# Diagonal blocks of 32 tokens for levels one to five, and another place for norm's last part

**Trace summary.** The page is one execution under the profiler, slowest core; times in us unless marked ns, Lnnn a source line. Parts: engine busy times, 40 slices in busy tenths (PEclk is TensorE's granted clock), DMA queues, the critical chain, the costliest instruction groups (busy, mean ns, idle before and its releaser), DMA issues. The chain is left out here.

```text
span 1498.6 us, 24426 instructions
## 1 busy us (share of the span) xinstructions
PE 1300.9 (87%) x7533; PEld 937.7 (63%) x7534; DVE 954.4 (64%) x1671; ACT 712.1 (48%) x1537; POOL 398.7 (27%) x491
## 2 busy tenths in 40 slices
PE   1368878889899899898898988999869999999997
PEld 0257766667677676676676666777554555555554
DVE  6899989889899888989998985611141222222221
ACT  4465577585676675767767756443200110011000
POOL 5325504415225144052351350000001111111111
PEclk9756789999999999999999999999958999999999
DMA  4702202212113022121130210000058330010000
GB/s 94 229 21 49 62 19 48 54 38 49 43 33 75 6 72 55 37 48 36 40 75 17 48 27 1 19 19 11 29 210 310 115 109 31 30 35 25 24 16 4
DMA packets 124733, 84.81 MB, mean 57 GB/s; under 512 B 86056, under 2 KB 118902, under 8 KB 124240
## 3 DMA queue, kind: packets, MB, share of 16 engines
q1 hardware_dynamic: 120656, 74.00, 17.6%
q0 software_dynamic: 3968, 9.45, 1.9%
HBM read 70.63 MB, written 10.81 MB: 54 GB/s over the span
## 5 line engine op out<-in xcount | busy, mean ns | idle before, releaser
L953 PE MATMUL ph<-xT,w_in_sb 128*128 128x256 f32 x1152 | 271.7, 386 | 8.9 <-DVE gT L1182 8.9
L938 PE MATMUL acc<-w_out_sb,gT 128*128 128x392 f32 x768 | 273.8, 500 | 0.0
L1132 DVE TENSOR_TENSOR feat<-feat,decay 96x768 f32<-96x768 f32 x224 | 225.3, 1044 | 42.3 <-PE sc L870 24.6
L953 PEld LDWEIGHTS ph<-xT,w_in_sb 128*128 128x128 f32 x1152 | 216.0, 193 | 44.6 <-DVE gT L1182 12.1
L376 POOL TENSOR_TENSOR scan<-total 128x252 f32<-128x252 f32 (+2 forms) x90 | 78.3, 870 | 551.5 <-ACT total L621 541.6
L1414 ACT ACTIVATE hid<-p 128x512 f32<-128x512 f32 x62 | 37.0, 597 | 354.9 <-PE pht L1466 251.0
L938 PEld LDWEIGHTS acc<-w_out_sb,gT 128*128 128x128 f32 x768 | 144.1, 193 | 85.6 <-issue 4.9
L1456 PE MATMUL p<-ring,xgT 128*128 x372 | 173.6, 604 | 4.6 <-issue 4.6
L1477 PE MATMUL po<-ring,hidT 128*128 x496 | 165.2, 486 | 0.7 <-DVE hidT L1603 0.7
L870 PEld LDWEIGHTS sc<-feat,mixed 96*128 96x128 f32 x960 | 130.5, 208 | 47.2 <-DVE attn L1138 21.3
L870 PE MATMUL sc<-feat,mixed 96*128 96x128 f32 x960 | 140.5, 299 | 22.1 <-DVE attn L1138 19.0
(11 more groups left out here) (178 smaller groups left out, 1959.8 us busy)
## 6 DMA issues: line engine op xcount, KB each, us to landing
ring<-in_moe_w SPq DMA_DIRECT2D x16, 1536.0 KB, 12.1
ra<-in_a_re SPq DMA_DIRECT2D x32, 144.0 KB, 2.9
ra<-in_a_im SPq DMA_DIRECT2D x32, 144.0 KB, 2.9
rq<-in_q SPq DMA_DIRECT2D x32, 144.0 KB, 2.9
rk<-in_k SPq DMA_DIRECT2D x32, 144.0 KB, 3.1
rows<-in_q SPq DMA_DIRECT2D x64, 72.0 KB, 2.2
rows<-in_k SPq DMA_DIRECT2D x64, 72.0 KB, 2.3
vt<-in_v SPq DMA_DIRECT2D x64, 72.0 KB, 2.3
```

What stands on the lines that cost most here:

```text
L938: mm = pe.matmul(acc[t][:, 0:DM + NE], gT[:, par, f2 * TP + t * P:f2 * TP + (t + 1) * P], w_out_sb[:, 2 * j + f2, :], start=(j == 0 and f2 ...
L953: mm = pe.matmul(ph[par][:, f2 * TP:(f2 + 1) * TP], w_in_sb[:, kk, (2 * j + f2) * P:(2 * j + f2 + 1) * P], xT[:, kk, p * TP:(p + 1) * TP], ...
L1132: nc.vector.tensor_mul(both, both, factor).then_inc(updated[hh], 1)
```

**Timings so far.**

- time, median of 3 (lowest to highest): 1494.5 us (1494.07 to 1495.59)
- the profiled execution: time, span: 1500.4 us, 1498.6 us
- its mean granted TensorE clock: 0.937
- PE busy: 1300.9 us, 87% of the span
- DVE busy: 954.4 us, 64%
- ACT busy: 712.1 us, 48%
- POOL busy: 398.7 us, 27%

**Computes.**

```python
# attention, for each batch and head (D = 48, S = 768)
scale = minimum(mag, 0.999) / (mag + 1e-06)          # mag = |a_re + i a_im|
for t in range(S):
    S_re, S_im = ar * S_re - ai * S_im + outer(k[t], v[t]), ar * S_im + ai * S_re
    y[t] = q[t] @ S_re
# dense:   x = softplus(x @ w_in) @ w_out            (384 -> 2048 -> 384)
# experts: e = argmax(x @ w_gate + bias); out = gate * (relu(x @ w1[e]) @ w2[e])
```

**Patch.** Scores of levels one to five lie within diagonal blocks of 32 tokens. The product of a chunk becomes four products of 32 by 32, each written to its own 32 partitions, so that a head pair's scores fill 96 elements a partition where they filled 384; the masks and the masked copies shrink with them, and go into a buffer `near`. VectorE makes the diagonal of `near` by one product. ScalarE's `spread` copies the blocks of `near` into `attn`, which starts as zeros, once level five is done. The turned scores of `cross` go to a buffer of their own. Norm's part 2 is cut into `n2` and `n3`, which now run behind levels one and two of the next unit, and `diag` runs at the end of a unit. The order of the loads in a unit is changed, ScalarE's `squares`, `offset` and `x5` stand later, and the masks are made on VectorE, at the start, from numbers that GpSimd writes.

```diff
-ACT_SLOT = ("w0 p2a p2b w1 soft x1 squares w2 p3a p3b w3 soft double w4 p4a p4b soft r0 r1 x3 diag w5 pre p5a p5b r2 r3 soft "
-            "root w6 b6a b6b soft w7 q0 q1 b7a b7b x5 q2 q3 k0 k1 w8 k2 k3 p1a p1b keys0 keys1 keys2 keys3 soft offset "
-            "cross0 cross1 tot y0 y1")
+ACT_SLOT = ("w0 p2a p2b w1 soft x1 w2 p3a p3b squares w3 soft double w4 p4a p4b soft r0 r1 x3 w5 pre p5a p5b r2 r3 soft "
+            "root w6 b6a b6b spread soft w7 q0 q1 b7a b7b q2 q3 k0 k1 offset w8 k2 k3 x5 p1a p1b keys0 keys1 keys2 keys3 soft "
             "cross0 cross1 tot y0 y1")
-DVE_SLOT = ("1a 1b P1a P1b m1 soft diag 2a 2b P2a P2b m2 soft 3a 3b P3a P3b m3 soft n0 4a 4b P4a P4b m4 soft apply "
-            "5a 5b P5a P5b m5 soft featq featk 6a 6b m6 7a 7b m7 soft n1 c1 c2 c3 c4 c5 state0 state1 n2")
+DVE_SLOT = ("1a 1b P1a P1b m1 soft n2 2a 2b P2a P2b m2 soft n3 3a 3b P3a P3b m3 soft n0 4a 4b P4a P4b m4 soft apply "
+            "5a 5b P5a P5b m5 soft featq featk 6a 6b m6 7a 7b m7 soft n1 c1 c2 c3 c4 c5 diag state0 state1")
...
-                till(norm_step, base + 1)
+            if part == 3:
+                till(norm_step, base - 1)
                 ops.scalar_tensor_tensor(out=work[:, :], in0=work[:, :], scalar=2.0, in1=inv[:, :],
                                          op0=ALU.add, op1=ALU.mult).then_inc(norm_step, 1)
...
                     if third:
                         load_a(*third)
-                        load_qk(*third)
+                    if u > 0:
+                        place_y(b, u - 1)
                     if not is_last(b, u):
                         load_v(*following(b, u))
                     if third:
-                        load_rows(*third)
-                    if u > 0:
-                        place_y(b, u - 1)
+                        load_qk(*third)
                     for i in range(GU):
                         if ends_piece(b, u, i) is not None:
                             store_piece((b - 1) * PB + ends_piece(b, u, i))
+                    if third:
+                        load_rows(*third)
...
-                for h in range(NH):
-                    for c in range(NC):
-                        x = h * NC + c
-                        act.activation(attn[u % 2][:, h, c * C:(c + 1) * C], ident[:, :], ACT.Copy,
-                                       scale=same[:, x:x + 1]).then_inc(same_put, 1)
+                for blk in range(C // BLK):
+                    mine = slice(blk * BLK, (blk + 1) * BLK)
+                    copy = act.activation(
+                        attn[u % 2][mine, :, :].rearrange("p h (c x) -> p h c x", c=NC)[:, :, :, blk * BLK:(blk + 1) * BLK],
+                        near[u % 2][mine, :, :].rearrange("p h (c x) -> p h c x", c=NC), ACT.Copy)
+                copy.then_inc(spreaded, 1)
...
                     for c in range(NC):
-                        mm = pe.matmul(view(sc[hh], c * (C // 2), [[HS // 2, 2], [1, C // 2]]), mixed[:, hh, c * C:(c + 1) * C],
-                                       view(f, base + c * C + w, [[3 * HS - w, 2], [2 * w, C // (2 * w)], [1, w]]),
-                                       start=True, stop=True)
+                        for blk in range(C // BLK):
+                            t0 = c * C + blk * BLK
+                            o = sc[hh][blk * BLK:(blk + 1) * BLK, :]
+                            o = bass.AP(o.tensor, o.offset + c * (BLK // 2), [list(o.ap[0]), [NR // 2, 2], [1, BLK // 2]])
+                            mm = pe.matmul(o, mixed[:, hh, t0:t0 + BLK],
+                                           view(f, base + t0 + w, [[3 * HS - w, 2], [2 * w, BLK // (2 * w)], [1, w]]),
+                                           start=True, stop=True)
                     mm.then_inc(scored[hh], 1)
...
                     dve.wait_ge(same_ready, g + 1)
+                    wait(dve, spreaded, g - 1)
+                    nc.vector.tensor_mul(view(near[u % 2], 0, [[BLK, NH * NC], [1, BLK]]),
+                                         view(near_one, 0, [[0, NH * NC], [1, BLK]]),
+                                         view(same, 0, [[1, NH * NC], [0, BLK]])).then_inc(same_put, 1)
...
-                nb = HS // (2 * w)
+                nb = NR // (2 * w)
                 nc.vector.copy_predicated(
-                    view(attn[u % 2], hh * 2 * HS + w, [[HS - w, 2], [2 * w, nb], [1, w]]),
-                    view(masks, (j - 1) * HS, [[HS // 2, 2], [w, nb], [1, w]]).bitcast(I32),
-                    view(sc[hh], 0, [[HS // 2, 2], [w, nb], [1, w]])).then_inc(used[hh], 1)
+                    view(near[u % 2], hh * 2 * NR + w, [[NR - w, 2], [2 * w, nb], [1, w]]),
+                    view(masks, (j - 1) * NR, [[NR // 2, 2], [w, nb], [1, w]]).bitcast(I32),
+                    view(sc[hh], 0, [[NR // 2, 2], [w, nb], [1, w]])).then_inc(used[hh], 1)
...
+            def make_masks():
+
+                dve.wait_ge(consts, ALL_CONSTS)
+                for hh in range(2):
+                    nc.vector.memset(sc[hh][:, :], 0.0).then_inc(places, 1)
...
             dve.sem_inc(g_ready, FREE)
+            make_masks()
             words = DVE_PREP.split()
```

More of the change, by code:

```diff
@@ L25 @@
 NMASK = 5
+BLK = 1 << NMASK
+NR = NC * BLK
 DM = H * D
@@ L67 @@
            "q0 q1 down 7a 7b q2 q3 k0 k1 w8 up k2 k3 keys0 keys1 keys2 keys3 down cross0 cross1 state0 state1 tot out0 out1")
-ACT_PREP = ("squares root offset tot double squares r0 r1 r2 r3 diag root pre q0 q1 q2 q3 k0 k1 k2 k3 p1a p1b offset "
+ACT_PREP = ("squares root offset tot double squares r0 r1 r2 r3 root pre q0 q1 q2 q3 k0 k1 k2 k3 p1a p1b offset "
             "tot1")
-ACT_SLOT = ("w0 p2a p2b w1 soft x1 squares w2 p3a p3b w3 soft double w4 p4a p4b soft r0 r1 x3 diag w5 pre p5a p5b r2 r3 soft "
-            "root w6 b6a b6b soft w7 q0 q1 b7a b7b x5 q2 q3 k0 k1 w8 k2 k3 p1a p1b keys0 keys1 keys2 keys3 soft offset "
+ACT_SLOT = ("w0 p2a p2b w1 soft x1 w2 p3a p3b squares w3 soft double w4 p4a p4b soft r0 r1 x3 w5 pre p5a p5b r2 r3 soft "
+            "root w6 b6a b6b spread soft w7 q0 q1 b7a b7b q2 q3 k0 k1 offset w8 k2 k3 x5 p1a p1b keys0 keys1 keys2 keys3 soft "
             "cross0 cross1 tot y0 y1")
-DVE_PREP = "n0 n1 c1 c2 c3 c4 c5 n2 diag scan n0 apply featq featk n1 c1 c2 c3 c4 c5 n2"
-DVE_SLOT = ("1a 1b P1a P1b m1 soft diag 2a 2b P2a P2b m2 soft 3a 3b P3a P3b m3 soft n0 4a 4b P4a P4b m4 soft apply "
-            "5a 5b P5a P5b m5 soft featq featk 6a 6b m6 7a 7b m7 soft n1 c1 c2 c3 c4 c5 state0 state1 n2")
+DVE_PREP = "n0 n1 c1 c2 c3 c4 c5 n2 n3 diag scan n0 apply featq featk n1 c1 c2 c3 c4 c5"
+DVE_SLOT = ("1a 1b P1a P1b m1 soft n2 2a 2b P2a P2b m2 soft n3 3a 3b P3a P3b m3 soft n0 4a 4b P4a P4b m4 soft apply "
+            "5a 5b P5a P5b m5 soft featq featk 6a 6b m6 7a 7b m7 soft n1 c1 c2 c3 c4 c5 diag state0 state1")
 def token(word):
@@ L242, in attention_and_dense @@
         attn = [sb(f"attn{i}", [P, NH, HS]) for i in range(2)]
-        masks = sb("masks", [P, NMASK, 2, HS // 2])
+        masks = sb("masks", [P, NMASK, NR])
+        place_i = sb("place_i", [P, 8], I32)
+        place = sb("place", [P, 8])
+        crossed = sb("crossed", [P, 2, HS])
+        near_one = sb("near_one", [P, BLK])
+        near = [sb(f"near{i}", [P, NH, NR]) for i in range(2)]
         same = sb("same", [P, NH * NC])
@@ L291, in attention_and_dense @@
         same_put = sem("same_put")
+        places = sem("places")
+        spreaded = sem("spreaded")
         turned = sem("turned")
@@ L313, in norm @@
             g = b * UB + u
-            base = g * NNORM + (0, 2, 4)[part]
+            base = g * NNORM + (0, 2, 4, 6)[part]
             def till(sem, value):
@@ L349, in norm @@
                                          op0=ALU.max, op1=ALU.mult).then_inc(norm_step, 1)
-                till(norm_step, base + 1)
+            if part == 3:
+                till(norm_step, base - 1)
                 ops.scalar_tensor_tensor(out=work[:, :], in0=work[:, :], scalar=2.0, in1=inv[:, :],
                                          op0=ALU.add, op1=ALU.mult).then_inc(norm_step, 1)
-                till(norm_step, base + 3)
+                till(norm_step, base + 1)
                 till(doubled, g)
@@ L540, in _ @@
                                pattern=[[-1, P]], channel_multiplier=1).then_inc(consts, 1)
-            pool.memset(masks[:, :, :], 1.0).then_inc(consts, 1)
-            n_consts = 6
+            pool.iota(place_i[:, 0:1], pattern=[[0, 1]], base=0, channel_multiplier=1).then_inc(consts, 1)
+            pool.iota(near_one[:, :], pattern=[[1, BLK]], base=0, channel_multiplier=0,
+                      allow_small_or_imprecise_dtypes=True).then_inc(consts, 1)
             for j in range(NMASK):
                 w = 1 << j
-                n = C // (2 * w)
                 for part in range(2):
[L548 to L555, removed]
+                    at = j * NR + part * NR // 2
+                    pool.iota(prod2[:, at:at + NR // 2].rearrange("p (c n w) -> p c n w", c=NC, w=w),
```

(70 more changed lines are left out.)

**Predicted.** TensorE and VectorE were taken to pace each other at some 57 us a unit. With neither saving counted in full, 3 us in each of sixteen units, 48 us, less about 3 us for masks, gave 1449 us, range 1420 to 1476.

**After the run.** Run time went up by 1.2%.

The kernel got slower: 1514.8 us (1514.27 to 1515.72) beside 1495.05 us for the kernel before on the same chip, a ratio of 1.0123 (95% interval 1.0105 to 1.014). The forecast was 1449 us, faster.

The account below looks back on a forecast made before the run.

Parts of the forecast that it names:

- off the path: ScalarE: it loses twelve copies and gains four, taken to lie off the path, with no time counted.
- products of 32 by 32 cost as level six's do: TensorE, levels one to five: 0.32 us a group instead of 0.88, saving 5.6 us a unit.
- the masked copy costs as a 96-element operation: VectorE: a masked copy falls from 0.69 us to 0.26 us, like the 96-element subtraction.
- VectorE's saving: Masked copies: 4.3 us a unit less, against about 0.5 us for the diagonal product; norm's move eats most of it.
- norm's move: VectorE: moving norm's last part frees some 3 us behind the state but puts 5 us into the levels.
- the gain of 3 us a unit: Whole unit: neither engine's saving counted in full, 3 us of 57 gained.
- The count of units: Up to about 980 us: the 3 us gain comes in each of sixteen units, 48 us.
- The masks cost what was forecast: Start of the kernel: masks that VectorE makes before its first work cost about 3 us.
- The counter-case of the prediction: Levels: moved 5 us and later loads stretch every pass, small products cost as large: 1 us a unit, 1510 us; slower 0.08.

Follow-up runs that it names:

- the blocks alone: Kernel after with norm's last part, diag, squares, offset, x5 and loads as in the kernel before: 1508.93 us; with the spread also behind the keys: 1473.92 us.

**Why the prediction was wrong.**

The prediction was 1449 us, faster with a chance of 0.87; the kernel took 1514.8 us, 1.2% slower.

The main cause is where the change puts ScalarE's spread. The prediction said that ScalarE loses twelve copies and gains four, "off the path". That step failed. The twelve copies stood in the middle of the levels, where ScalarE waits often (108.7 us for VectorE's features between 100 and 880 us); the four stand behind level six, where ScalarE has copies, a softplus and the q features to do without a pause and TensorE waits for it. With the spread alone moved behind the keys the kernel took 1476.65 us, 38 us less, and was 1.2% faster than before. With the spread where the change puts it and norm's last part and the loads as before it took 1508.93 us, still 0.8% slower. In the mean of eleven units, the fourth to the fourteenth of sixteen, the stretch from level seven to the last feature copy is 7.92 us before, 12.26 after, and 8.15 with the spread moved.

The prediction had no term for the clock, and about half of the loss in that stretch is the clock's. Moving the spread gave back 4.1 us there: 2.16 because the feature copies start earlier, which is about what the four copies take, at 0.52 us each, and 1.95 because TensorE's products behind the wait are faster. These are the turning of k and one `up` of the dense layer (twelve products), which took 4.50 us in the mean of the eleven units after, 3.06 before and 3.00 with the spread moved. In one unit `up` took 5.06 us for 2.76: TensorE, busy 1.27 of 5.00 us while it waits, comes out of the gap at a granted clock of 0.52. Eleven products without use put into the gap brought `up` back to 2.76 us in each of the eleven units, and the kernel took 1503.39 us, 11 us less with more work. The Trainium skill's page "TensorE: Matmul & The Clock Gate", section "HAM oscillation — how this bites in real kernels", describes idle waits, there for a DMA, after which each burst of products starts slow; this trace agrees, with 5.06 and 2.76 us for the same twelve products behind a wait for ScalarE.

That products of 32 by 32 cost as level six's do was right: 0.35 us a group, 0.32 forecast and 0.88 before. On small outputs in separate 32-partition strips the Trainium skill's "TensorE: Matmul & The Clock Gate" says, in the section "Why this matters for your kernels", that they run at the same time. The trace fits that, with four times as many products in 0.4 of the busy time, though no run here took the placing apart.

That the masked copy costs as a 96-element operation was right: 0.24 us, 0.26 forecast. In the levels most of VectorE's saving counts: ten copies save 4.5 us a unit, the new diagonal product costs 0.56 to 0.73, and with the blocks alone and norm's order as before the levels are 3.1 us shorter.

That norm's move frees some 3 us at the end of a unit and puts 5 us into the levels was right in kind: 3.05 us at the end, and 3.6 us more in the levels than with the blocks alone, though `diag` left them. (The row it was read from, 2.50 us ahead of the product at 527.09, shows a wait that began when norm had ended; the plain step at 463.88 shows norm holding the product up.) But the two cancel, and the prediction let the move count as the gain of 3 us a unit. Moved alone on the kernel before, norm's part took it from 1498 to 1542 us. With the spread behind the keys it gained nothing: a unit takes 57.33 us with norm's move and 57.42 without it, and the kernel 1476.65 and 1473.92 us, ratios to before of 0.9878 (0.9853 to 0.9903) and 0.9826 (0.9802 to 0.9851). The blocks alone give that gain.

The count of units was the second size that was off. Three us in each of sixteen units made 48; with the spread out of the way a unit gains 2.6 us, close to the forecast, but in the eleven units of the middle only. The first three, which run nearly without the dense layer, are 10 us longer together than before (171.0 for 160.9). TensorE waits 7.5 us there for the spread, and in the second and third unit the products behind that wait are slower than before (3.97 us for 2.16, and 2.69 for 1.48, for those of the keys). Products added elsewhere in these units raised the mean granted clock between 100 and 200 us from 0.57 to 0.80, but neither the wait nor these products got shorter, and the three units took 169.7 us. How much of the 10 us is the wait and how much the clock stays open. The masks cost what was forecast: VectorE's first work on the inputs starts 3.2 us later (10.71 for 7.52). But the first unit's level one starts no later (62.8 for 64.9), as norm's part for the second unit had left the start; with that part put back it starts at 65.2.

The counter-case of the prediction, every pass of the levels stretched and small products as dear as large ones, gave 1510 us, near the measured time by chance: the levels are only 0.5 us longer, and the products are cheap.

**What to carry to other kernels.**

An engine that is idle half of the time is not off the path everywhere. Before work on it is called free, read the place in its list where the new instructions go: what it does just ahead, and who waits for what it does next. And when an engine in front of TensorE becomes later, look at the granted clock behind the gap: the same products there took up to 5.06 us for 2.76.

**What the runs showed of the hardware.**

More work on TensorE made a kernel faster: with eleven unused products a unit, put where TensorE waits for ScalarE, it took 1503.39 us for 1514.8. And a mean clock says little of the products that count. Products added in the first units raised it from 0.57 to 0.80 over 100 us, while the products behind TensorE's wait, in the second unit, took 3.97 us with them and without, and the kernel got no faster (ratios to the kernel before of 0.9884 and 0.9878).
